# TensorE's program for attention as a loop over pairs of units, and the routing stage rearranged around halves of the tokens

### What does this kernel compute?

```python
# attention with feature maps, for every head
proj = x @ w_phi                                    # x is q or k, 64 -> 128
proj = proj - max(abs(proj), axis=-1)
phi(x) = concatenate([exp(proj), exp(-proj)])       # 256 features
out = (phi(q) @ (phi(k).T @ v)) / (phi(q) @ sum(phi(k)) + 1e-6)
# moe 1, soft slots: x is 2304 x 512, 32 slots
logits = x @ phi
d = softmax(logits, over tokens); slot_input = d.T @ x
slot_out[e] = relu(slot_input[e] @ w1[e]) @ w2[e]   # 8 experts x 4 slots
x = softmax(logits, over slots) @ slot_out
# moe 2, every token through every expert, P from 8 rounds of Sinkhorn
out = sum over e of P[:, e] * (relu(x @ w1[e]) @ w2[e])
```

### What was edited?

TensorE's program for attention's units 2 to 7 becomes a loop of three turns with two units in each; the waits in it compare against values that follow from the loop's counter. Before the twelve transposes of each `t_shifted` stand two products of one column, into a column that is not otherwise used. The transposed x is kept as two arrays, the first 256 tokens of each batch and the other 320, and its tiles are transposed in that order. The first array's four slots are loaded as soon as its logits are done. Three more slots lie where x was and are loaded when the slots' input has been summed, and three tiles that lay there move into slots used first. The softmax over tokens is formed from the logits in PSUM before they are turned by token, with one maximum per group of rows that is corrected by a factor later. The second weights of both mixtures are laid out so that one row of a chunk is 4 KB in one piece rather than two of 2 KB. ScalarE issues some copies of the combined weights that SyncE issued, the Sinkhorn rounds start one step later, and 60 of the identity transposes in the first mixture's second half are left out.

```diff
+HALF = [2 * P, S - 2 * P]
+XT_ORDER = [BT * b + j for b in range(B) for j in range(2)] + [BT * b + j for b in range(B) for j in range(2, BT)] + list(range(BT * B, NT))
+SWAPPED = 3
...
     if n >= 2 * CHUNKS:
         return BASE_SLOTS + n - 2 * CHUNKS, 2
+    if NSLOT <= n < NSLOT + SWAPPED:
+        return n, 1
     return SLOT_ORDER[n % NSLOT], n // NSLOT + 1
...
-    xT = at("xT", [P, KT, N], XT0)
+    xT = [at("xT0", [P, KT, B, HALF[0]], XT0), at("xT1", [P, KT, B, HALF[1]], XT0 + KT * B * HALF[0] * 4)]
...
-             for i in range(NSLOT)]
+                else SL0 - SLOT if i == BELOW else C3 - N * 4 - 2 * D * 4 if i < NSLOT else X0 + P * 4 + D * 4 + F * 4 + SLOT * (i - NSLOT))
+             for i in range(NSLOT + SWAPPED)]
+    hs1, hT0, hT1 = [at(name, shape, SL0 + SLOT * SLOT_ORDER[i])
+                     for i, (name, shape) in enumerate((("hs1", [P, F]), ("hT0", [P, FT, P]), ("hT1", [P, FT, P])))]
...
-            if n >= NSLOT:
+            if s >= NSLOT:
+                eng.wait_ge(spart_ready, 1)
+            elif n >= NSLOT:
 
                 eng.wait_ge(chunk_used, SLOT_ORDER.index(s) + 1)
...
-                eng.dma_start(wslot[s][:, :].rearrange("p (i d) -> p i d", i=2), w2_c[4 * hf + g, r]).then_inc(slot_loaded[s], 16)
+                eng.dma_start(wslot[s][:, :], moe_w2[4 * hf + g, r]).then_inc(slot_loaded[s], 16)
...
             sp.wait_ge(divided, NI * U)
             for n in range(BASE_SLOTS - LATE_EARLY, BEFORE_LATE):
                 if n == BASE_SLOTS + 2:
+                    sp.wait_ge(lgp_ready, 1)
+                elif n == BASE_SLOTS + 2 + KT * B * HALF[0] * 4 // SLOT:
                     sp.wait_ge(lgp_ready, 2)
                 load_chunk(sp, n)
...
-
-                    done = LATE_PASSES[1 if p == 2 else 3][1]
-                    sp.wait_ge(a_hi, 6 if p == 2 else 8)
-                    sp.wait_ge(a_lo, 6 if p == 2 else 8)
-                    for g, e in enumerate(done):
-                        move_a(sp, g, e)
...
+                            if p % 2 == 1:
+                                act.wait_ge(a_lo, 5 + p)
+                                for g, done in enumerate(LATE_PASSES[p][1]):
+                                    move_a(act, g, done)
...
+            act.wait_ge(cmax_found, 1)
+            A(ex_l[:, :HALF[0]], ps[4][:, :HALF[0]], ACT.Exp, bias=sm[:, 1:2], accum_out=sm[:, 2:3]).then_inc(d_exp, 1)
+            A(ex_l[:, HALF[0]:S], ps[5][:, :HALF[1]], ACT.Exp, bias=sm[:, 1:2], accum_out=sm[:, 3:4])
+            A(ex_l[:, S:S + LEFT], ps[5][:, HALF[1] - LEFT:HALF[1]], ACT.Exp, bias=sm[:, 1:2]).then_inc(d_exp, 1)
+
...
+            V.reduce_max(sm[:, 25:26], ps[4][:, :HALF[0]], AX.X)
+            dve.wait_ge(lgp_ready, 2)
+            link(V.reduce_max(sm[:, 26:27], ps[5][:, :HALF[1]], AX.X))
+            V.tensor_scalar(sm[:, 1:2], sm[:, 25:26], sm[:, 26:27], -1.0, ALU.max, ALU.mult).then_inc(cmax_found, 1)
+            V.tensor_tensor(sm[:, 0:1], sm[:, 25:26], sm[:, 26:27], ALU.max).then_inc(cmax_stored, 1)
...
+            dve.wait_ge(dtok_ready, 1)
+            full_tiles(d_tok, ps[6]).then_inc(d_stored, 1)
...
-            def t_shifted(u, g):
+            def t_shifted(u, g, par, ramp=False):
 
                 m = NG * u + g
                 pe.wait_ge(shifted, 2 * NG * u + NG + g + 1)
-                if g == 0 and u > 0:
+                if g == 0 and not ramp:
                     pe.wait_ge(divided, NI * (u - 1) + 4)
-                if m > 0:
+                if not (ramp and g == 0):
                     pe.wait_ge(q_feat, 2 * m)
+                for half in range(2):
+                    rows = slice(64 * half, 64 * half + 64)
+                    M(dt_bank(half)[:, 511:512], ident[rows, :], ident[rows, 0:1], start=True, stop=True)
                 for r in range(2):
                     for j in range(GT):
                         for half in range(2):
                             rows, col = slice(64 * half, 64 * half + 64), GT * 64 * r + 64 * j
-                            ins = TR(dt_bank(half)[:, col:col + 64], dq[rows, m % 2, r, j, :], ident[rows, rows])
+                            ins = TR(dt_bank(half)[:, col:col + 64], dq[rows, (par + g) % 2, r, j, :], ident[rows, rows])
                 ins.then_inc(dt_ready, 2)
 
...
+
+            unit(0, 0, prev=False, ramp=True)
+            unit(1, 1, second=True)
+            with pe.Fori(0, (U - 2) // 2) as i:
+                for par in range(2):
+                    unit(2 * i + 2 + par, par)
+            unit(U, 0, own=False)
 
             pe.wait_ge(consts_built, 2)
             pe.wait_ge(divided, NI * (U - 2))
-            for T in range(NT):
-                if T == BT * (B - 1):
+            for n, T in enumerate(XT_ORDER):
+                if T // BT == B - 1:
+                    pe.wait_ge(divided, NI * (U - 1) + T % BT + 1)
+                elif T == NT - 1:
                     pe.wait_ge(divided, NI * U)
-                if T >= 4:
...
             for nh in range(2):
-
-                tiles = BT * (B - 1) + 3 if nh == 0 else NT
-                pe.wait_ge(xt_act, (tiles + 1) // 2)
+                tiles = 2 * B if nh == 0 else NT
+                pe.wait_ge(xt_act, tiles // 2)
                 pe.wait_ge(xt_dve, tiles // 2)
                 for kt in range(KT):
                     for g in range(B):
-                        col = S * g + half * nh
-                        ins = M(ps[4 + nh][NS * g:NS * g + NS, :half], phi_sb[:, kt, :], xT[:, kt, col:col + half], start=(kt == 0), stop=(kt == KT - 1))
+                        ins = M(ps[4 + nh][NS * g:NS * g + NS, :HALF[nh]], phi_sb[:, kt, :], xT[nh][:, kt, g, :], start=(kt == 0), stop=(kt == KT - 1))
                 ins.then_inc(lgp_ready, 1)
-            pe.wait_ge(lg_dve, 1)
+            keep_warm(8, ps[3])
...
+            by_token(ex_l).then_inc(dtok_ready, 1)
+            pe.wait_ge(cmax_stored, 1)
+            TR(ps[0][0:1, 0:P], sm[:, 0:1], ident[:, :]).then_inc(cmax_row, 1)
+            keep_warm(6, ps[3])
+            pe.wait_ge(d_stored, 1)
...
+                    M(ps[1][:, 8:9], gsel[:, :], sm[:, 28:29], start=True, stop=True).then_inc(dsum_ready, 1)
+                for g in range(B):
+                    M(ps[2][NS * g:NS * g + NS, :], d_tok[:, BT * g + j, :], x_sb[:, BT * g + j, :], start=(j == 0), stop=False)
+            pe.wait_ge(d_stored, 2)
...
-            keep_warm(10, ps[3])
+            by_token(lg).then_inc(ltok_ready, 1)
+            keep_warm(2, ps[3])
...
-                        keep_warm((0, 8, 26, 34)[fc], ps[2])
+                        keep_warm((0, 0, 4, 4)[fc], ps[2])
...
@@ -1175,6 +1207,8 @@
         rows = slice(64 * hh, 64 * hh + 64)
         v[:, rows, :, STRADDLE + hh, :DH], v[:, rows, :, STRADDLE + hh, DH] = tokens[:, rows, :, STRADDLE], 1.0
     laid["v"] = v.reshape(U, P, 2, VCOLS)
+    for name in ("moe_w2", "moe2_w2"):
+        laid[name] = laid[name].reshape(E, FT // 2, 2, P, D).transpose(0, 1, 3, 2, 4).reshape(E, FT // 2, P, 2 * D)
     laid["w_phi"] = np.concatenate([laid["w_phi"], laid["w_phi"]], axis=0)
     for name in _INS:
```

More of the change, by code:

```diff
@@ L46 @@
 SINK = 8
-SINK_AT = 3
+SINK_AT = 4
 GATE_COL = 480
@@ L159, in build @@
         q_loaded, k_loaded, v_loaded = sem("q_loaded"), sem("k_loaded"), sem("v_loaded")
-        slot_loaded = [sem(f"slot_loaded{i}") for i in range(NSLOT)]
+        slot_loaded = [sem(f"slot_loaded{i}") for i in range(NSLOT + SWAPPED)]
         pj_ready = sem("pj_ready")
@@ L219, in hidden_bank, with xt_psum, xt_view @@
             return ps[ft % HB]
-        def xt_psum(T):
-            if T < BT * B:
[L223 to L230, removed]
+        def xt_psum(n):
+            if XT_ORDER[n] < BT * B:
+                return ps[n % 4][:, :].rearrange("p (k s) -> p k s", k=KT)
+            return ps[n % 4][:, :].rearrange("p (k b s) -> p k b s", k=KT, b=2)
+        def xt_view(n):
+            T = XT_ORDER[n]
+            if T < BT * B:
+                b, j = T // BT, T % BT
+                return xT[j // 2][:, :, b, P * (j % 2):P * (j % 2) + P]
             b = 2 * (T - BT * B)
-            return xT[:, :, :].rearrange("p k (b s) -> p k b s", s=S)[:, :, b:b + 2, BT * P:]
+            return xT[1][:, :, b:b + 2, 2 * P:]
         def st_view(hf):
@@ L409, in _ @@
                     q_features(u, 0, 1)
[L412 to L421, removed]
+            for n in range(0, NT, 2):
+                act.wait_ge(xt_ready, n + 1)
+                A(xt_view(n), xt_psum(n), ACT.Copy).then_inc(xt_act, 1)
+            act.wait_ge(cmax_found, 1)
+            A(ex_l[:, :HALF[0]], ps[4][:, :HALF[0]], ACT.Exp, bias=sm[:, 1:2], accum_out=sm[:, 2:3]).then_inc(d_exp, 1)
+            A(ex_l[:, HALF[0]:S], ps[5][:, :HALF[1]], ACT.Exp, bias=sm[:, 1:2], accum_out=sm[:, 3:4])
+            A(ex_l[:, S:S + LEFT], ps[5][:, HALF[1] - LEFT:HALF[1]], ACT.Exp, bias=sm[:, 1:2]).then_inc(d_exp, 1)
+            A(lg[:, :HALF[0]], ps[4][:, :HALF[0]], ACT.Copy)
```

(169 more changed lines are left out.)

43 lines of the change are left out of this document (15 added, 28 removed).

### Where does the old version spend its time?

The page is one execution under the profiler, slowest core; times in us unless marked ns, Lnnn a source line. Parts: engine busy times, 40 slices in busy tenths (PEclk is TensorE's granted clock), DMA queues, the critical chain, the costliest instruction groups (busy, mean ns, idle before and its releaser), DMA issues.

```text
span 1101.0 us, 19053 instructions
## 1 busy us (share of the span) xinstructions
PE 1086.3 (99%) x7865; PEld 889.1 (81%) x7865; DVE 481.5 (44%) x939; ACT 312.0 (28%) x669; POOL 8.4 (1%) x20
## 2 busy tenths in 40 slices
PE   8999999899999999999999999999999999999998
PEld 8999964577688888888888888888888888888886
DVE  6898852235553433334334333442343324433332
ACT  5566531222122333223212222222132212222210
POOL 1000000000000000000000000000000000000000
PEclk9999999999999999999999999999999999999999
DMA  7676349948531010011001100110011001000111
GB/s 258 225 267 228 112 159 359 384 165 249 158 96 39 20 49 10 1 29 39 11 1 29 49 1 3 34 43 1 1 39 39 1 1 40 18 1 32 45 48 48
DMA packets 39957, 91.65 MB, mean 83 GB/s; under 512 B 5184, under 2 KB 5440, under 8 KB 39872
## 3 DMA queue, kind: packets, MB, share of 16 engines
q1 hardware_dynamic: 39872, 90.42, 24.7%
HBM read 82.02 MB, written 4.72 MB: 79 GB/s over the span
## 4 chain that ended last, share of the span: by engine, by line
PE 96%; DMA 2%; ACT 1%; DVE 1%; issue 0%; SPq 0%; POOL 0%; POOLq 0%; ACTq 0%
PE ps L1111 24%; PE ps L1110 24%; PE ps L1109 24%; PE pj L1091 6%; PE pj L795 4%; PE ps L826 4%; PE ps L857 3%; PE ps L972 1%; PE ps L1044 1%; DMA wslot<-in_moe_w_dram 1%; PE ps L810 1%; PE ps L1004 1%; PE pj L910 1%; DMA w1late<-in_moe_w_dram 1%; PE pj L780 1%; PE ps L780 1%
## 5 line engine op out<-in xcount | busy, mean ns | idle before, releaser
L1111 PE MATMUL ps<-w2hl,hsp 128*128 128x512 f32 x1152 | 452.1, 392 | 0.0
L1110 PE MATMUL ps<-w2hl,hsp 128*128 128x512 f32 x1152 | 450.6, 391 | 0.0
L1109 PE MATMUL ps<-w2hl,hsp 128*128 128x512 f32 x1152 | 449.2, 390 | 0.1
L715 DVE SCALAR_TENSOR_TENSOR hsp<-pj,hsp 128x384 fp32r<-128x384 f32 x382 | 191.0, 552 | 523.1 <-ACT hsp L465 523.1
L465 ACT ACTIVATE hsp<-pj 128x384 fp32r<-128x384 f32 x382 | 162.3, 492 | 650.5 <-PE pj L1091 650.5
L1111 PEld LDWEIGHTS ps<-w2hl,hsp 128*128 128x128 f32 x1152 | 216.2, 188 | 45.9
L1109 PEld LDWEIGHTS ps<-w2hl,hsp 128*128 128x128 f32 x1152 | 216.4, 188 | 43.6 <-issue 1.3
L1110 PEld LDWEIGHTS ps<-w2hl,hsp 128*128 128x128 f32 x1152 | 216.2, 188 | 42.0
L723 DVE SCALAR_TENSOR_TENSOR acc<-ps,p_cur,acc 128x512 f32<-128x512 f32 x126 | 93.6, 743 | 12.8 <-PE ps L1111 12.8
L1091 PE MATMUL pj<-ct,a_cur 128*128 128x384 f32 x288 | 68.2, 338 | 0.0
L1091 PEld LDWEIGHTS pj<-ct,a_cur 128*128 128x128 f32 x288 | 53.2, 187 | 9.4
(11 more groups left out here) (153 smaller groups left out, 512.0 us busy)
## 6 DMA issues: line engine op xcount, KB each, us to landing
wslot<-in_moe_w_dram SPq DMA_DIRECT2D x68, 512.0 KB, 7.0
w1late<-in_moe_w_dram SPq DMA_DIRECT2D x56, 256.0 KB, 5.4
w2raw<-in_moe_w_dram SPq DMA_DIRECT2D x56, 256.0 KB, 2.6
vb<-in_v_dram SPq DMA_DIRECT2D x8, 650.0 KB, 4.0
qT<-in_q_dram SPq DMA_DIRECT2D x8, 576.0 KB, 3.8
out_dram<-acc SPq DMA_DIRECT2D x16, 256.0 KB, 2.0
kT<-in_k_dram SPq DMA_DIRECT2D x7, 576.0 KB, 6.1
a_all<-ast SPq DMA_DIRECT2D x28, 128.0 KB, 2.3
```

The lines of the kernel that those rows point to most:

```text
L715: V.scalar_tensor_tensor(out=hsp[par][:, 1, ft, :], in0=hidden_bank(n, ft)[:, :CH], scalar=0.0, in1=hsp[par][:, 0, ft, :].bitcast(FP32), o ...
L1109: M(ps[4 + tt][:, :], hi, w[:, 0, ft, :], start=(ft == 0), stop=False)
L1110: M(ps[4 + tt][:, :], hi, w[:, 1, ft, :], start=False, stop=False)
L1111: ins = M(ps[4 + tt][:, :], lo, w[:, 0, ft, :], start=False, stop=(ft == FT - 1))
```

### How long did it take before?

| what | value |
|---|---|
| median of 3 runs | 1102.98 us (1102.78 to 1103.21) |
| the profiled execution | 1102.92 us, its span 1101.0 us |
| TensorE busy | 1086.3 us, 99% of the span |
| VectorE, ScalarE busy | 481.5 us, 312.0 us |
| chain that ended last | TensorE 96%, DMA 2%, ScalarE 1%, VectorE 1% |
| granted TensorE clock | full in every slice |
| bytes moved by DMA | 91.65 MB, of which 1.06 MB instructions |

### What was predicted before the run?

TensorE's products were taken to bound attention, and the weight stream the stretch to the second mixture. Terms of -5.5 + 1.5 + 1.5 us gave -2.5 us, so 1100.5 us, between 1095 and 1110.

### What happened to the run time?

Change in run time: +1.2%.

The changed kernel took 1116.56 us (median of 4 runs, 1114.76 to 1116.73) against 1103.03 us before: a ratio of 1.0119, with a 95% interval of 1.0102 to 1.0137. It is about 13.5 us slower.

A forecast was written before the change was run, and what follows sets the result against it.

The forecast's parts named there:

- two stretches: Attention, limited by TensorE's own products, and attention to the second mixture, limited by the stream of weight chunks.
- The gain behind attention: Between attention and the second mixture: earlier loads, more slots and longer rows keep weights coming, put at -5.5 us.
- loads that start after the first part of the logits: Behind attention: four slots start loading after the first half of 256 columns, about 2.3 us earlier.
- three more slots: Behind attention: they keep the weight stream from drying up while used slots come free, worth 1 to 2 us.
- longer rows: Weight stream behind attention: longer rows may add up to 1 us of gain.
- The identity transposes taken out: Behind attention: 34 transposes of 3.86 us only fill waits, so taking some out leaves room for the gain.
- the 11.66 us of the chain: Between attention and the second mixture: read as one wait for DMA on the weight chunks.
- The one-column products: In attention: 48 added products at 31 ns each cost about 1.5 us, all on the chain.
- The loop itself: In attention: turning back twice and waits on computed values add issue gaps, 1.5 us, mostly hidden behind queued products.
- the strongest way to a slower kernel: In attention: register work of some 25 waits per unit stays unhidden, 0.08 us each, 12 us, ending at 1110.5 us.

### Why was the prediction wrong?

The forecast was 1100.5 us (1095 to 1110), a little faster; the kernel took 1116.56 us.

**The main cause of the measured loss is that ScalarE, and no longer SyncE, issues the 28 DMA copies of the combined weights (128 KB each), and its ReLU stands in line behind them.** Given to the kernel before alone, this part took it from 1102.03 to 1116.68 us (ratio 1.0136, 1.0119 to 1.0153); taken out of the changed kernel alone, it brought the time to 1101.67 us (ratio to the kernel before 0.9998, 0.9988 to 1.0007). In the profile of the changed kernel ScalarE's ReLU stands for 14.74 and 10.86 us at the two groups of copies, of which the issuing itself is 11.56 and 7.60 us. VectorE then gets to the Sinkhorn sum late, and TensorE stands for 11.7 us in two waits. Behind each wait its clock is at the lower of its two levels for some microseconds: the granted clock was 0.61 from 284 to 290 us and 0.56 from 321 to 327 us, and twelve products took 3.56 and not 1.85 us. The slow products cost about 2.3 us after the first wait (twelve in 3.56 rather than 1.85 us, three in 1.26 rather than 0.72) and 1.6 us after the second (eight at 0.43 rather than 0.23 us each). Waits and slow products make 15.6 us, out of the 16.7 us by which a lead of 2.8 us at 235 us became a lag of 13.9 us of span.

**The step that failed** is that the sum stopped at two stretches, attention and the routing behind it, and took the long last stage as unchanged. The move of the copies from one engine to another was in the diff and was given no price; it cost 14.7 us. A price could be had: the trace of the kernel before shows SyncE issuing these very copies (timeline of SyncE: start us, us, line, operation, tiles).

```profile
269.69 10.13 SPq L260 DMA_DIRECT2D a_all<-ast  x16
...
303.14 7.50 SPq L260 DMA_DIRECT2D a_all<-ast  x12
```

That is 17.6 us of issuing, moved to an engine whose next work is the ReLU that VectorE and, behind it, TensorE wait for. (On ScalarE it took 11.56 and 7.60 us.) The busy share misleads here: ScalarE is busy 28% of the span, but in the kernel before VectorE's part of the hidden units stood 523.1 us in all for that ReLU. The Trainium skill, "DMA: Bandwidth & Descriptors", section "Issuing engines are not separate DMA queues", says that starting DMAs on several engines saves only the time that the sequencer takes to initiate them. No run here measures that saving by itself; the runs show the other side of it: the median issue took 591 ns on SyncE and 614 ns on ScalarE, so nothing became cheaper, it was only paid elsewhere.

**The gain behind attention was forecast rightly in its sum**, at 5.5 us: loads that start after the first part of the logits (2.3 us), three more slots (1 to 2 us), longer rows (up to 1 us). From the transposes of x to the first late weight products the changed kernel took 90.0 us, the kernel before 95.95, so 5.9 us less; in the profiles of the other three kernels with the new routing it was 5.2 to 6.9 us less. No run takes the reasons apart, but the traces say something of each. The first load behind the logits is issued at 155.75 us, 10.0 us after attention's end at 145.74 us; before, it was 154.81 us, 12.2 us after 142.65. That is 2.15 us earlier, close to the 2.3 forecast. Longer rows were likely taken too low: from 185 to 190 us, with the DMA engines full in both, they moved 411 GB/s and not 389, and at these rates the 32 chunks of second weights (16.8 MB) would come some 2.3 us sooner, an estimate. The identity transposes taken out were given nothing, as only filling waits: in the kernel before the last products on chunks began at 207.7 us, behind 38 transposes, where their last chunk had landed at 206.8 us, so the transposes may have cost up to 0.9 us. The forecast also read the 11.66 us of the chain as one wait; it is one load's way from issue to landing, and TensorE's waits for chunks made 0.9 us.

**The one-column products were mis-sized**, at 1.5 us for 48 of them, worked out from twelve transposes in 0.37 us. Leaving them out of a written-out program took the time from 1101.81 to 1097.06 us, 4.75 us, or 0.2 us for each pair before a group of transposes; by the distance of two units it is 0.59 us a unit (16.62 against 16.03 us), 4.7 us in all. A float32 product of one column is two instructions in the trace and loads 128 columns of weights each time; a transpose is one. That doubles the count; at 31 ns each it explains 3.0 us, and the rest stays open.

**The loop itself was mis-sized the other way.** The forecast had 1.5 us for turning it and for its waits on computed values, and 12 us as the strongest way to a slower kernel, at 0.08 us for each wait, a price that no row of the trace before showed. (With its own terms, -5.5 + 1.5 + 12 on 1103, that way ends at 1111 and not 1110.5 us.) With the units written out again the ratio to the kernel before was 1.0000, with the loop 0.9998; these times resolve some 1.5 us, and a unit without a gap took 16.62 and 16.61 us: no cost, and no gain that can be seen. The opposite guess, made after the result, that the loop saves 1 to 2 us of gaps in the supply of instructions, was not borne out by the same run.

Put together: 5.9 us gained behind attention, some 4.8 us lost to the one-column products, nothing for the loop, and 14.7 us lost to the copies make 13.6 us; 13.5 us were measured. That they meet so closely is in part luck, since the terms come from different runs and the first from single profiles. The kernel with the copies on SyncE, the units written out and no one-column products took 1097.06 us (ratio 0.9955), 5.0 us less than the kernel before beside it: close to the gain behind attention. In its profile a lead of 6.8 us at the first late weight products (231.77 against 238.60 us) is 5.7 us at the end, with a wait of 1.4 us for late weights between.

### What carries over to other kernels?

Price every DMA that moves to another engine by what stands behind it in that engine's program, not by the engine's busy share: 16 copies of some 0.6 us each held up a ReLU that VectorE and TensorE needed next. Where the work is already done on another engine, its price stands in the trace before. Go through every hunk of a long diff and give each a place on the chain, also where its stage looks unchanged. A product with a single column was not free here, where short products set the time (0.2 us for a pair): count the instructions that it becomes in a trace, weight loads included, before pricing it.

### What was not expected of the hardware?

- Sixteen copies of 128 KB took ScalarE 11.56 us to issue, 0.72 us each on the mean (two of them took 1.17 and 1.35 us), and the median of all 28 was 614 ns; on SyncE it was 591 ns. Loads of 256 KB took SyncE 0.43 us in the chain before.
- An idle stretch of TensorE of 6.69 us was followed by some 5 us at the lower of its two clock levels (granted clock 0.61 from 284 to 290 us, then 1.00).
- A loop on TensorE with some 25 waits per unit against the counter's values, beside products that follow each other every 36 ns or so, cost nothing that could be measured: attention ended at 146.30 us with it and at 146.42 us without.
- The same attention program, written out and without the one-column products, ended at 140.69 us (the kernel before with the copies on ScalarE), 141.48 us (the changed kernel with the copies on SyncE) and 142.65 us (the kernel before) in three profiles; with the products it ended at 145.74 to 146.42 us in three others. Single profiles differ by up to 2 us there, so that attention looked only 3.1 us longer after the change. About 1 us of these 2 are gaps in which the chain shows TensorE waiting for nothing: from 25 us to attention's end those over 0.05 us sum to 0.7, 0.95 and 1.8 us in the order above. What makes the gaps stays open.
